# The first three chunks of a gated linear attention reordered on four engines, with throwaway products in TensorE's first waits

## The chip, the cores and the metric

The kernel runs on one core of a Trainium2 chip. Times are device microseconds of one execution, from launch to end. A profiled execution gives, beside its time, a trace of every instruction. "us" is microseconds. The engines are TensorE (PE in rows; its weight loads PEld), VectorE (DVE), ScalarE (ACT), GpSimd (POOL) and SyncE (SP), which here only issues DMAs.

## The reference

Three stages follow each other. The first is a recurrence over 768 time steps for 4 x 8 batches and heads of width 40, with exponential input and forget gates, which the kernel computes in chunks of 128 steps. The second sends each of the 3072 tokens to the expert with the largest logit out of 8 (two layers, 320 to 1024 to 320). The third is a soft mixture over 32 slots of 8 more experts.

```python
for t in range(S):
    m_new = np.maximum(f_gate[:, :, t] + m, i_gate[:, :, t])
    f_stab = np.exp(f_gate[:, :, t] + m - m_new)
    i_stab = np.exp(i_gate[:, :, t] - m_new)
    m = m_new
    C = f_stab[:, :, None, None] * C + i_stab[:, :, None, None] * np.einsum('bhd,bhe->bhde', vt, kt)
    n = f_stab[:, :, None] * n + i_stab[:, :, None] * kt
    h_tilde = np.einsum('bhde,bhe->bhd', C, qt)
    denom = np.maximum(np.abs(np.einsum('bhd,bhd->bh', n, qt)[:, :, None]), 1.0)
    y[:, :, t] = o * h_tilde / denom      # o: sigmoid of the output gate
# then for every token: gate_w * relu(x @ w1[e]) @ w2[e], with e the argmax of x @ w_gate
# then d = softmax over tokens, slots = d.T @ x, experts on slots, softmax over slots @ slot_out
```

## The kernel before

Every engine has its own instruction queue, written out by hand in program order; an instruction starts when those ahead of it on its engine have started and its waits on semaphores are met. Nothing reorders work between iterations, so the place of a call in an engine's loop is its place in time.

The attention is cut into 24 chunks (`NT`), six chunks of 128 steps for each of four batches, in the order `ORDER`: the first chunk of the batches 0 to 3, then the second of each, and so on. So chunks 0 to 3 have no state behind them (c = 0), and chunk 4 is the first that reads one. Each engine runs its part of chunk i in iteration i of its loop, or in one of the next:

- TensorE: `exponents(i)` (L1258, products at L1270) computes the exponents of the decays of all heads from split gate sums; `scores(i)` (L1274, L1282) the products of q and k; `outputs(i)` (L1285) the weighted scores times the values (L1300), from chunk 4 on also q times the state (L1294); `new_state(i)` (L1304, L1311) the chunk's part of the state; `x_transpose` (L1317) and `router` (L1333) the logits of the second stage. `gate_columns()` (L1342) transposes the gates' exponentials into columns of tokens (L1348) and spreads the decays at the chunks' ends (L1351). `keep_warm(n, bank)` (L1253) makes n products of 128x256 of the identity into a bank that nobody reads; in the trace each of them is two instructions.
- ScalarE: `decays(i)` (L684) turns the exponents into decays, two instructions of 128x512 (L690); `out_gate(i)` (L698, L700) makes 1 + exp(-o); `state_blocks(i)` (L710) copies the state for TensorE. Ahead of the loop it takes the exponentials of the gates (L753, L754) and splits them (L744 to L746).
- GpSimd: `mask_decays(i)` (L500) sets the decays above the diagonal to zero; `state_values(i)` (L514) scales the values for the state; `decay_state` (L521); `finish_x(i)` (L530) makes the chunk's result; `gate_times_den(i)` (L538, L539) multiplies the output gate by the denominator; `expand_gates(c)` (L548, L550) prepares the exponents of the four chunks of c, from chunk 4 on. At chunk 2 it also makes a set of constants (L599 to L611).
- VectorE: the scans over the gates (L892 to L925); `weigh(i)` (L955) multiplies scores by decays; `numerators(i)` (L968 to L972) and `denominators(i)` (L980) read the outputs; `gate_reciprocal(i)` (L946) is 1 over gate times denominator; `next_state(i)` (L990, L992) adds up the state. `rest_of_gates()` (L936 to L941), in iteration 1, ends with the decay columns in SBUF and signals `g_ready`, for which GpSimd's loop and the first `new_state` wait.
- SyncE: `load(i)` brings q and k (448 KB, L381) and k, v and o (484 KB, L382) of chunk i into one of three buffers, once the outputs, the gate and the new state of chunk i - 3 are done; `store` (L388) and a part of an expert's weights (L401 to L406) stand between the loads.

The decays lie in two buffers (`dec[i % 2]`), the weighted scores in two (`pr`), the gates in three (`eo`), and the banks of scores and of outputs are single, so `weigh(i)` frees the scores' banks for `scores(i + 1)`.

After the attention come the routing of tokens, the experts' tiles (TensorE, L1422 to L1450), and the soft mixture.

Of the kernel before, what the change touches and what calls it, by code (L numbers as in the profile page):

```python
# [46 lines left out]
def build(nc, i_gate, f_gate, qk_rows, kvo_rows, w_gate, phi, w1_main, w1_rest, w2, v1_main, v1_rest, v2, out):  # L47
# [7 lines left out]
    NT = B * C  # L55
# [16 lines left out]
    with ExitStack() as ctx:  # L72
# [401 lines left out]
        def _(pool):  # L474
# [103 lines left out]
            ch.step(g.memset(ph[KD[2][1]:P, 2, :], 0.0))  # L578
            ch.step(g.memset(ph[KD[2][1]:KD[2][1] + 1, 2, :], 1.0))
            pool.sem_inc(pads_ready, 1)  # L580
            pool.wait_ge(g_ready, 1)
            for i in range(NT + 2):
                c, b = ORDER[min(i, NT - 1)]
                if 1 < i < NT:
                    value_ones(i)
                if i < STATES:
                    state_values(i)
                    if c > 0:
                        decay_state(i)
                if i >= 2:  # L590
                    finish_x(i - 2)
                if 0 < i and i + 1 < NT:
                    mask_decays(i + 1)
                if 1 <= i <= NT:
                    gate_times_den(i - 1)
                if i < NT and b == 1 and c + 1 < C:
                    expand_gates(c + 1)
                if i == 2:
                    ch.step(g.memset(ones_bf[:, :], 1.0))  # L599
                    ch.step(g.memset(before_bf[:, :], 1.0))  # L600
                    ch.step(g.affine_select(out=before_bf[:, :], in_=before_bf[:, :], compare_op=ALU.is_gt, fill=0.0,
                                            base=0, pattern=[[1, P]], channel_multiplier=-1))
                    ch.step(g.iota(col_iota[:, :], pattern=[[1, P]], base=0, channel_multiplier=0, allow_small_or_imprecise_dtypes=True))
                    ch.step(g.iota(tile_iota[:, :], pattern=[[P, 32]], base=0, channel_multiplier=0, allow_small_or_imprecise_dtypes=True))
                    g.iota(token_tile[:, :], pattern=[[1, NT]], base=1, channel_multiplier=0, allow_small_or_imprecise_dtypes=True)
                    ch.step(g.tensor_copy(col_iota_bf[:, :], col_iota[:, :]))
                    g.iota(token_row[:, :], pattern=[[0, 1]], base=0, channel_multiplier=1, allow_small_or_imprecise_dtypes=True)
                    g.iota(no_token[:, :], pattern=[[P, TILES]], base=P * NT, channel_multiplier=1, allow_small_or_imprecise_dtypes=True)
                    g.memset(keep[:, :, :], 1.0)
                    ch.step(g.memset(tile_iota[:, 0:1], -1.0))  # L610
                    ch.step(g.memset(keep[:, :, 0:1], 0.0))  # L611
                    pool.sem_inc(consts, 1)
                if i >= STATES:
                    split_low_piece(i - STATES)
# [67 lines left out]
        def _(act):  # L682
# [66 lines left out]
            high_parts(FIRST)  # L749
            decays(0)  # L750
            decays(1)
            act.wait_ge(g_rest, 1)
            s.activation(gr, gr, ACT.Exp).then_inc(g_exp, 1)  # L753
            s.activation(gf, gG, ACT.Exp).then_inc(g_exp, 1)  # L754
            high_parts(REST)
            for i in range(NT + 3):
                if 0 < i and i + 1 < NT:
                    decays(i + 1)
                if i < NT:
                    out_gate(i)  # L760
                if 1 <= i <= STATES:
                    state_blocks(i - 1)
                if i >= 7 and (i - 3) % B == 0:
                    logit_rows((i - 3) // B - 1)
                if i >= 8 and (i - 3) % B == 1:
                    logits((i - 3) // B - 1)
                if i >= 3:
                    token_columns(i - 3)
                if 17 <= i < 17 + len(HIGH_PIECES):
                    high_piece(i - 17)  # L770
# [109 lines left out]
        def _(dve):  # L880
# [111 lines left out]
                    v_.tensor_copy(state[b], d).then_inc(state_ready, 1)  # L992

            for i in range(NT + 2):
                if i >= 2:
                    gate_reciprocal(i - 2)
                if i < NT:
                    weigh(i)
                if i == 0:
                    rest_of_sources()  # L1000
                if 1 <= i <= NT:
                    numerators(i - 1)
                    denominators(i - 1)
                if i == 1:
                    rest_of_gates()
                if 1 <= i <= STATES:
                    next_state(i - 1)
# [242 lines left out]
        def _(pe):  # L1250
            mm = nc.tensor.matmul
            tr = nc.tensor.transpose
            def keep_warm(n, free):  # L1253

                for _ in range(n):
                    mm(free[:, 0:2 * P], ident[:, :], ident[:, :].unsqueeze(1).broadcast_to([P, 2, P]), start=True, stop=True)
# [96 lines left out]
                last.then_inc(g_tr, 1)  # L1353

            pe.wait_ge(consts, 1)
            keep_warm(13, bank[6])
            exponents(0)
            for i in range(NT + 3):
                if i + 1 < NT:
                    exponents(i + 1)  # L1360
                if i < NT:
                    scores(i)
                if 1 <= i <= NT:
                    outputs(i - 1)
                if i == 1:
                    gate_columns()
                if 2 <= i <= STATES + 1:
                    pe.wait_ge(state_ready, i - 1)
                if i >= 7 and (i - 3) % B == 0:
# [312 lines left out]
```

## Time and profile before

| | us |
|---|---|
| median of three timed executions | 550.98 |
| lowest, highest | 549.76, 554.21 |
| the profiled execution | 553.9 |
| its span, first to last instruction | 552.2 |
| TensorE busy | 489.9 (89%) |
| GpSimd busy | 329.1 (60%) |
| VectorE busy | 285.8 (52%) |
| ScalarE busy | 197.1 (36%) |

The mean granted clock of TensorE over the span is 0.922 of 2.4 GHz. The engines work at the same time, so their busy times don't add up to the span. Busy time of matmuls is pipelined and its ends are modelled. In a time line, equal instructions that follow each other are one row with their count.

### The profile page before, as it was taken

What the parts mean: (1) busy time and instruction counts of PE and PEld (TensorE: products, weight loads), DVE (VectorE), ACT (ScalarE), POOL (GpSimd) and SP (SyncE); (2) the same over time, 40 slices, a digit from 0 to 9 for tenths busy, and PEclk for the clock granted to TensorE, in tenths of its full rate; (3) what the DMA queues carried; (4) which work ended last, traced back from release to release, by engine and by line L of the source; (5) the groups of instructions that cost most, each with busy time, mean ns of one, the idle gap of its engine ahead of it and who ended that gap; (6) DMA issues with size and microseconds to landing.
All of it is one profiled execution on the core that took longest, in us unless ns stands there. A gap on an engine that the chain in (4) does not pass through costs nothing.

```text
span 552.2 us, 11190 instructions
## 1 busy us (share of the span) xinstructions
PE 489.9 (89%) x3917; PEld 413.4 (75%) x3917; DVE 285.8 (52%) x588; ACT 197.1 (36%) x427; POOL 329.1 (60%) x303
## 2 busy tenths in 40 slices
PE   6798999999993159999999999999998999988963
PEld 4687898888782148989898988998897988872322
DVE  7767787767875857434344344344443443432114
ACT  2534464546632303233324242333332242421003
POOL 3587877778685056579896959693594335042000
PEclk9668999999986569999999999999999999997976
DMA  8049887978720033363463425240515760019928
GB/s 225 0 154 277 270 291 220 291 256 263 242 96 24 2 95 109 108 189 130 103 192 103 144 84 163 88 158 13 166 62 186 254 199 24 1 39 276 365 121 286
DMA packets 30260, 86.53 MB, mean 157 GB/s; under 512 B 4720, under 2 KB 15072, under 8 KB 28160
## 3 DMA queue, kind: packets, MB, share of 16 engines
q1 hardware_dynamic: 23408, 75.07, 42.6%
q0 software_dynamic: 2480, 5.59, 4.0%
q10 hardware_dynamic: 4320, 5.15, 2.7%
q8 instruction: 36, 0.59, 0.5%
q14 instruction: 16, 0.13, 0.1%
HBM read 72.67 MB, written 8.37 MB: 147 GB/s over the span
## 4 chain that ended last, share of the span: by engine, by line
PE 60%; DVE 13%; POOL 10%; issue 9%; DMA 4%; ACT 1%; SPq 1%; another core or an unknown queue 1%; DVEq 0%; POOLq 0%; ACTq 0%
PE bank L1439 7%; PE bank L1441 6%; PE bank L1440 6%; PE bank L1422 6%; PE bank L1423 5%; PE bank L1424 5%; PE bank L1450 4%; PE bank L1317 4%; DVE ys L955 3%; DMA arena<-in_moe_w_rows_dram 3%; PE bank L1425 3%; PE bank L1426 3%; POOL hb L539 3%; PE bank L1300 2%; PE bank L1566 1%
## 5 line engine op out<-in xcount | busy, mean ns | idle before, releaser
L1439 PE MATMUL bank<-W_high,h_high 128*128 x248 | 79.5, 321 | 0.7 <-DVE h_low L1176 0.7
L653 POOL TENSOR_TENSOR W_high<-W,ones 128x3072 fp32r<-128x3072 f32 (+1 forms) x12 | 58.6, 4884 | 31.6 <-PE bank L1441 31.6
L1440 PE MATMUL bank<-W_high,h_low 128*128 x248 | 76.6, 309 | 0.0
L1441 PE MATMUL bank<-W_low,h_high 128*128 x248 | 76.5, 309 | 0.0
L620 POOL TENSOR_TENSOR W_low<-W,W_high 128x3072 fp32r<-128x3072 f32 (+1 forms) x12 | 75.2, 6269 | 0.9
L946 DVE RECIPROCAL hb<-hb 128x320 f32<-128x320 f32 x24 | 51.7, 2153 | 30.7 <-POOL hb L539 30.7
L835 ACT ACTIVATE h_high<-bank 128x512 fp32r<-128x512 f32 x62 | 33.7, 596 | 90.6 <-PE bank L1450 84.7
L665 POOL DMA_INDIRECT combine_slots<-gates,back_i x31 | 29.9, 964 | 56.3 <-ACT gates L815 24.6
L1161 DVE TENSOR_SCALAR hb<-bank 128x512 f32<-128x512 f32 x31 | 21.4, 692 | 79.5 <-PE bank L1426 79.4
L1422 PE MATMUL bank<-W_high,x_high 128*128 x124 | 52.4, 423 | 3.2 <-DVE x_high L1156 3.2
L1300 PE MATMUL bank<-ys 128*128 128x123 f32 (+2 forms) x384 | 52.2, 296 | 0.0
L1300 PEld LDWEIGHTS bank<-ys 128*128 128x128 f32 x384 | 50.8, 213 | 0.7 <-issue 0.4
L1423 PE MATMUL bank<-W_high,x_low 128*128 x124 | 49.1, 396 | 0.0
L1424 PE MATMUL bank<-W_low,x_high 128*128 x124 | 49.0, 395 | 0.0
L1439 PEld LDWEIGHTS bank<-W_high,h_high 128*128 128x128 f32 x248 | 46.7, 188 | 2.4 <-issue 2.4
L1176 DVE TENSOR_TENSOR h_low<-bank,h_high 128x512 fp32r<-128x512 f32 x62 | 39.9, 686 | 14.7 <-ACT h_high L835 13.4
L1440 PEld LDWEIGHTS bank<-W_high,h_low 128*128 128x128 f32 x248 | 46.7, 188 | 0.0
L1441 PEld LDWEIGHTS bank<-W_low,h_high 128*128 128x128 f32 x248 | 46.6, 188 | 0.0
L637 POOL DMA_INDIRECT ys<-x_tokens,slot_i x29 | 30.9, 1065 | 21.7 <-DMA ys<-x_tokens,slot_i 16.7
L1102 DVE COPY yc<-pen 128x1 f32<-128x1 f32 x31 | 4.8, 154 | 65.7 <-PE bank L1441 63.2
L1317 PE MATMUL bank<-ident,xs 128*128 128x128 f32 x165 | 29.0, 285 | 9.6 <-POOL xs L530 4.9
L1282 PEld LDWEIGHTS bank<-ys 48*128 48x128 f32 x384 | 26.0, 204 | 15.3 <-issue 12.2
(269 smaller groups left out, 1051.5 us busy)
## 6 DMA issues: line engine op xcount, KB each, us to landing
ys<-in_kvo_rows_dram SPq DMA_DIRECT2D x24, 484.0 KB, 5.6
ys<-in_qk_columns_dram SPq DMA_DIRECT2D x24, 448.0 KB, 4.7
W<-in_moe_w_rows_dram SPq DMA_DIRECT2D x8, 1280.0 KB, 10.0
W<-in_moe_w_main_dram SPq DMA_DIRECT2D x8, 1024.0 KB, 6.1
W<-in_moe_w_rows_dram SPq DMA_DIRECT2D x8, 640.0 KB, 10.8
xs<-ys ACTq DMA_DIRECT2D x29, 160.0 KB
W<-in_moe_w_rest_dram SPq DMA_DIRECT2D x16, 256.0 KB, 6.8
W<-in_moe_w_main_dram SPq DMA_DIRECT2D x8, 512.0 KB
```

Of the source, the lines that this page charges most:

```text
L620: g.tensor_tensor(W_low[:, w], W[:, w], W_high[:, columns(e % 2, part_)].bitcast(F32), ALU.subtract).then_inc(w_split[part_], 1)
L653: g.tensor_tensor(W_high[:, columns(e % 2, part_)], w, ones[:, 0:1].broadcast_to(list(w.shape)), ALU.mult).then_inc(high_ready, 1)
L946: v_.reciprocal(eo[i % 3], eo[i % 3]).then_inc(recip_ready, 1)
L1176: v_.tensor_tensor(h_low[:, 4 * g:4 * g + 4, :], bank[2 + g][:, :].rearrange("p (k t) -> p k t", k=4), h_high[:, 4 * g:4 * g + 4, :].bitca ...
L1300: last = mm(bank[5][:, h * DA:z * DA], pr[i % 2][h % 2][:, h // 2, :], vt[i % 3][:, h:z, :].rearrange("p h d -> p (h d)"), start=True, sto ...
L1317: last = tr(dst[:, kk * P:(kk + 1) * P], src[:, kk * P:(kk + 1) * P], ident[:, :])
L1422: mm(dst, x_high[n][:, kk, :], high, start=(kk == 0), stop=False)
L1423: mm(dst, x_low[n][:, kk, :], high, start=False, stop=False)
L1424: mm(dst, x_high[n][:, kk, :], w1_at(W_low, slot, kk, half_, P), start=False, stop=False)
L1439: mm(dst, h_high[:, kk, :], high, start=(kk == 0), stop=False)
L1440: mm(dst, h_low[:, kk, :], high, start=False, stop=False)
L1441: last = mm(dst, h_high[:, kk, :], w2_at(W_low, slot, kk), start=False, stop=(kk == NF - 1))
```

## The change

TensorE's loop is unrolled for its first iterations. The new order is: 15 throwaway products (13 before), exponents 0, scores 0, exponents 1, two throwaways, exponents 2, two throwaways, scores 1, outputs 0, exponents 3, gate columns, scores 2, outputs 1, new state 0, new state 1, and from iteration 3 on the old loop. Before it was: exponents 0 and 1, scores 0, exponents 2, scores 1, outputs 0, gate columns, new state 0, exponents 3, scores 2, outputs 1, new state 1. ScalarE makes the decays of chunk 2 ahead of the gates' exponentials, GpSimd masks them ahead of its wait for `g_ready`, and VectorE's first reciprocal stands behind `weigh(2)`, no longer ahead of it.

```diff
--- before.py
+++ after.py
@@ -578,6 +578,7 @@
             ch.step(g.memset(ph[KD[2][1]:P, 2, :], 0.0))
             ch.step(g.memset(ph[KD[2][1]:KD[2][1] + 1, 2, :], 1.0))
             pool.sem_inc(pads_ready, 1)
+            mask_decays(2)
             pool.wait_ge(g_ready, 1)
             for i in range(NT + 2):
                 c, b = ORDER[min(i, NT - 1)]
@@ -589,7 +590,7 @@
                         decay_state(i)
                 if i >= 2:
                     finish_x(i - 2)
-                if 0 < i and i + 1 < NT:
+                if 1 < i and i + 1 < NT:
                     mask_decays(i + 1)
                 if 1 <= i <= NT:
                     gate_times_den(i - 1)
@@ -749,12 +750,13 @@
             high_parts(FIRST)
             decays(0)
             decays(1)
+            decays(2)
             act.wait_ge(g_rest, 1)
             s.activation(gr, gr, ACT.Exp).then_inc(g_exp, 1)
             s.activation(gf, gG, ACT.Exp).then_inc(g_exp, 1)
             high_parts(REST)
             for i in range(NT + 3):
-                if 0 < i and i + 1 < NT:
+                if 1 < i and i + 1 < NT:
                     decays(i + 1)
                 if i < NT:
                     out_gate(i)
@@ -992,10 +994,12 @@
                     v_.tensor_copy(state[b], d).then_inc(state_ready, 1)
 
             for i in range(NT + 2):
-                if i >= 2:
+                if i >= 3:
                     gate_reciprocal(i - 2)
                 if i < NT:
                     weigh(i)
+                if i == 2:
+                    gate_reciprocal(0)
                 if i == 0:
                     rest_of_sources()
                 if 1 <= i <= NT:
@@ -1353,17 +1357,26 @@
                 last.then_inc(g_tr, 1)
 
             pe.wait_ge(consts, 1)
-            keep_warm(13, bank[6])
+            keep_warm(15, bank[6])
             exponents(0)
-            for i in range(NT + 3):
-                if i + 1 < NT:
+            scores(0)
+            exponents(1)
+            keep_warm(2, bank[6])
+            exponents(2)
+            keep_warm(2, bank[6])
+            scores(1)
+            outputs(0)
+            exponents(3)
+            gate_columns()
+            scores(2)
+            outputs(1)
+            for i in range(1, NT + 3):
+                if i >= 3 and i + 1 < NT:
                     exponents(i + 1)
-                if i < NT:
+                if 3 <= i < NT:
                     scores(i)
-                if 1 <= i <= NT:
+                if 3 <= i <= NT:
                     outputs(i - 1)
-                if i == 1:
-                    gate_columns()
                 if 2 <= i <= STATES + 1:
                     pe.wait_ge(state_ready, i - 1)
                 if i >= 7 and (i - 3) % B == 0:
```

## Rows read from the trace of the kernel before

**Rows 1.** Chain of waits, 0 to 150 us: start us, us, what.

```profile
41.23 7.08 DMA ys<-in_qk_columns_dram
...
56.50 1.89 POOL exp_rows L548
```

**Rows 2.** Time line of TensorE: start, length, instructions, [idle before, releaser].

```profile
2.71 7.35 PE L1256 MATMUL bank<-ident 128*128 128x256 f32 x26 [2.71 <-POOLq L486]
...
13.14 1.19 PE L1270 MATMUL bank<-exp_rows,exp_cols 128*128 128x512 f32 x2 [1.26 <-ACT arena L690]
14.26 2.08 PE L1282 MATMUL bank<-ys 48*128 48x128 f32 x16
...
19.89 3.34 PE L1300 MATMUL bank<-ys 128*128 128x123 f32 x16
...
27.81 1.26 PE L1311 MATMUL bank<-ys 128*64 128x82 f32 x16 [2.66 <-POOL ys L514]
...
38.48 1.98 PE L1300 MATMUL bank<-ys 128*128 128x123 f32 x16
...
48.35 1.16 PE L1282 MATMUL bank<-ys 48*128 48x128 f32 x16 [1.65 <-DMA ys<-in_qk_columns_dram]
...
159.29 3.52 PE L1300 MATMUL bank<-ys 128*128 128x123 f32 x16
```

**Rows 3.** Time lines of ScalarE and of GpSimd, 0 to 70 us.

```profile
14.37 1.08 ACT L690 ACTIVATE arena<-bank 128x512 f32<-128x512 f32 x2 [1.37 <-PE bank L1270]
20.29 0.84 ACT L753 ACTIVATE gates<-gates 32x768 f32<-32x768 f32 x1 [4.84 <-DVE gates L925]
...
13.06 1.53 POOL L500 TENSOR_SCALAR_AFFINE_SELECT arena<-arena 128x1024 f32<-128x1024 f32 x1 [1.52 <-ACT arena L690]
...
26.93 1.43 POOL L514 TENSOR_TENSOR ys<-ys,gates 128x328 f32<-128x328 f32 x2 [5.61 <-DVE gates L941]
28.31 1.10 POOL L500 TENSOR_SCALAR_AFFINE_SELECT arena<-arena 128x1024 f32<-128x1024 f32 x1
...
36.63 0.24 POOL L538 TENSOR_SCALAR den<-den 128x8 f32<-128x8 f32 x1 [0.24 <-DVE den L980]
```

**Rows 4.** Time line of VectorE, 0 to 70 us.

```profile
11.97 0.81 DVE L918 TENSOR_TENSOR gates<-gates 32x640 f32<-32x640 f32 x1
...
13.56 2.38 DVE L920 TENSOR_TENSOR_SCAN gates<-gates 32x640 f32<-32x640 f32 x1
...
17.65 1.63 DVE L924 TENSOR_TENSOR gates<-gates 32x640 f32<-32x640 f32 x1
...
23.27 0.50 DVE L972 COPY ys<-bank 128x328 f32<-128x328 f32 x1 [1.81 <-PE bank L1300]
...
23.89 0.52 DVE L936 TENSOR_TENSOR sin_<-gates,ident 32x96 f32<-32x96 f32 x2
...
53.98 0.50 DVE L968 TENSOR_TENSOR ys<-bank,gates 128x328 f32<-128x328 f32 x1 [1.18 <-PE bank L1300]
```

**Rows 5.** By windows: busy us of each engine, granted clock, DMA share, GB/s.

```profile
9.05:12.46 3.41, 1.74 (x7) 0.85 (x5) 3.30 (x5) 0.55 (x2) 0.12 (x1) 1.00 1.03 266
12.46:22.70 10.24, 9.17 (x49) 7.41 (x50) 8.42 (x9) 4.03 (x8) 7.65 (x16) 0.50 0.08 18
22.70:26.10 3.40, 2.07 (x21) 1.75 (x20) 2.74 (x6) 3.32 (x7) 0.00 (x0) 0.99 0.00 0
26.10:36.30 10.20, 8.49 (x58) 7.49 (x60) 4.81 (x7) 3.28 (x8) 8.93 (x11) 0.50 0.30 96
...
50.00:53.40 3.40, 3.40 (x19) 3.40 (x18) 2.80 (x3) 1.74 (x4) 2.92 (x5) 0.51 1.06 294
...
149.00:152.40 3.40, 2.76 (x27) 2.19 (x28) 3.37 (x5) 3.37 (x7) 3.37 (x4) 1.00 0.55 188
...
155.80:159.25 3.45, 2.19 (x26) 1.92 (x25) 2.38 (x6) 1.43 (x3) 2.98 (x6) 1.00 0.15 52
```

**Rows 6.** Time line of SyncE's DMA issues, 0 to 70 us.

```profile
36.89 0.32 SPq L381 DMA_DIRECT2D ys<-in_qk_columns_dram  x1
```

## The prediction

> **What bounds the kernel now.** I read four kinds of view, in this order. The line of busy times names TensorE as the busiest engine, but that is a mean over several stages, and the change touches the first of them alone: the 24 chunks of the attention, in fact their first 50 us. The chain of waits [rows 1] says what a gain there has to shorten: it runs over GpSimd's wait for the decay columns and TensorE's products of chunks 0 to 2, then a load of 7.08 us for chunk 5 and the outputs of chunk 4, and from the numerators of chunk 4 on it changes only between VectorE and GpSimd; GpSimd's expanded gates (L548) are on it at 56.50. The time lines of the engines [rows 2 to 4] show the same stretch in detail. The view by windows [rows 5] gives TensorE's granted clock: 2.4 GHz (1.00) to 12.46 us, 1.2 GHz (0.50) to 22.7, 2.4 to 26.1, 1.2 to 36.3, and once more 1.2 from 50.0 to 53.4. The price of the lower level is in TensorE's time line: the outputs of a chunk (16 products) take 3.34 us at 19.89 and 1.98 at 38.48, its scores 2.08 us at 14.26 and 1.16 at 48.35 [rows 2].
>
> Since the chain repeats with GpSimd and VectorE from 56.50 us on, whatever reaches that point earlier should pass unchanged to the end: later stages wait for the attention's last chunk, and their loads are released by counters of the same work.
>
> **The change part by part.** Chunks are numbered from 0; times are those of the new order, worked out with durations at 2.4 GHz first.
>
> *Two more throwaway products ahead of the first wait.* 26 instructions, which are 13 products, took 7.35 us [rows 2], 0.57 us each; two more take 1.13 us of the 1.08 between 10.06 and the exponents at 11.14. Cost 0 to 0.05; I take 0.
>
> *Scores 0 ahead of exponents 1.* TensorE waited 1.26 us for ScalarE's first decays up to 13.14 [rows 2]; the 1.16 us of scores fit in. They need a load issued in the first 2 us, which scores 0 had long had at 14.26. Cost 0.
>
> *Throwaways behind exponents 1 and 2.* Exponents 1 run from 13.14 to 13.85 (half of their 1.19 us and the start of a product), two throwaways to 15.0; exponents 2 need the decays of chunk 1, a pair of 1.08 us on ScalarE [rows 3], at 15.0. The next two, to 16.9, stand in front of scores 1, which wait for weigh 0; that cannot start before VectorE's scan ends (13.56 + 2.38 = 15.94 [rows 4]) and takes 1.3, to 17.3. All four are hidden. If the clock has fallen, each pair costs more than the wait that it fills (rival 2).
>
> *Scores 1 and outputs 0 follow.* Scores 1 run 17.35 to 18.5, outputs 0 to 20.4 (before, to 23.23). VectorE: weigh 0 to 17.3, the sources to 19.9 (before, from 17.65 until ScalarE was released at 20.29, 2.6 us [rows 3, 4]), weigh 1 to 21.2, numerators and denominators 0 to 21.9, without the 1.81 us that it waited for outputs 0 [rows 4]. ScalarE's two exponentials of the gates (0.84 us each [rows 3]) end at 21.6, so VectorE goes on at once with L936. From there to GpSimd's start before took 26.93 - 23.89 = 3.04 us [rows 3, 4]: 21.9 + 3.0 = 24.9. TensorE's gate columns fit in between. **Gain at the decay columns: 26.9 - 24.9 = 2.0 us.**
>
> *Decays of chunk 2 earlier.* ScalarE makes them once weigh 0 has freed the buffer, 17.3 to 18.4, ahead of the exponentials that can't start before 19.9: hidden by 1.5 us. GpSimd's mask of 1.10 us stood at 28.31, ahead of the gate products and the expanded gates of chunk 1 on its queue [rows 3]; it moves into the wait of 5.61 us before 26.93. **Gain 1.1 us.** But it then runs at 21.3 to 22.4, beside L936 on VectorE, and the rows show a price for such pairs: L924, started at 17.65 beside a mask, took 1.63 us, L918, of the same shape, 0.81 [rows 4]; the mask at 13.06 took 1.53 us, the one at 28.31 1.10 [rows 3]. Bounds: 0 where they miss each other, 1.1 (a whole mask) where VectorE has just missed it; I take **0.5 us lost**, from L936's start at 21.9 to the mask's end at 22.4.
>
> The Trainium skill has a rule for this (SBUF — State Buffer, "Who interferes with whom"): a VectorE instruction with two inputs in SBUF and a GpSimd instruction that reads SBUF hold each other up for the whole instruction. It speaks against taking GpSimd's idle time as free; with that time free the sum below would be 4.5 us, not 4.0.
>
> *New state 0 behind outputs 1, and scores 2 ahead of both.* Scores 2 end at 24.0, outputs 1 at 26.0; new state 0 needs GpSimd's product at 26.2 (24.9, 0.5 of the mask, 0.75 of the product) in any case. Cover 0.2 us. New state 1, which stood behind scores 2 and outputs 1, comes near 28, and with it the load of chunk 4, issued at 36.89 before [rows 6].
>
> *Reciprocal 0 behind weigh 2.* Weigh 2 starts when state 0 is copied, near 27.5; reciprocal 0 would have waited for GpSimd until 28 and ends near 31. GpSimd wants it for x of chunk 0 only after expanding the gates, near 31.7. Cost 0, cover 0.7. The 0.24 us that GpSimd waited for VectorE's denominators 1 at 36.63 [rows 3] go too, since these are there at 31.5: **0.2 us gained.**
>
> *From there on* all of VectorE and GpSimd lies 2.0 + 1.1 - 0.5 + 0.2 = 2.8 us earlier. In chunk 4, before, numerators waited 1.18 us for outputs 4 [rows 4], because scores 5 had waited 1.65 for their load to 48.35 [rows 2] and the clock was at 1.2 GHz behind that [rows 5]. That load took 7.08 us [rows 1] as the load of chunk 4, a store and 1 MB of weights had been issued in the 4.3 us ahead of it (36.89 to 41.23). Chunk 4's is now issued some 8 us earlier and chunk 5's near 38; even 7.1 us would end at 45.2, when weigh 4 lets scores 5 start. **1.2 us gained**, 0 if the DMA queue is as full as before.
>
> **Sum:** 2.0 + 1.1 - 0.5 + 0.2 + 1.2 = 4.0 us. Against the profiled execution (553.9 us, a span of 552.2 and 1.7 around it) that gives 549.9. That execution is 2.9 us above the median of the timed ones, 550.98; nothing in the sum is proportional to the total, so it is taken off the median: **547.0 us**.
>
> **The clock.** All this takes 2.4 GHz up to about 26 us. Before its falls TensorE was busy 1.74 of 3.41 us (9.05 to 12.46), 2.07 of 3.40 (22.7 to 26.1) and 2.19 of 3.45 (155.8 to 159.25); with 2.76 of 3.40 (149.0 to 152.4) it kept its clock [rows 5]. For the new order I count, in three equal lengths from 12.46 to 22.7, about 2.8, 2.8 and 2.6 us: nearest the row that kept it, though not by much. Behind 28 TensorE is idle until the gates are expanded near 31, and I expect a fall there without a cost: outputs 2, at 3.34 us, end near 37.5, and numerators 2 stand behind weigh 3 on VectorE, near 38.3.
>
> **Rivals.** (1) *The clock falls between 16 and 23 us.* If before scores 2, these and outputs 1 take 0.92 + 1.36 us more, 1.0 of which the covers above hide: 1.3 lost, 548.3. If before outputs 0 already, the decay columns gain little, and some 3 us are lost: 550. For it: idle time stays before 17.35 and around the gate columns. (2) *The throwaways do harm*, the case on the slower side: the clock falls at 12.5 as before, which the little idle time left between 11.9 and 13.1 decides. A pair then takes twice 0.85 us (a product took 0.57 on the mean of a stretch whose first rows were slower; bounds 0.57 and twice that, I take the middle), exponents 2 start at 16.0, scores 1 at 18.9 and not at 17.88; outputs 0 end 1.1 us later than before, and exponents 3, gate columns, scores 2 and outputs 1 follow at the low clock to 32.5. New state 0, which ended at 29.07 [rows 2], ends 4.5 us later; state 0 holds up weigh 2 and reciprocal 0 on VectorE, x 0 comes 2.8 us late, and 1.2 come back at chunk 4: 552.6. Against it: scores 0 fill most of that idle time. (3) *More than the sum.* A fall at 159.25 made outputs near the attention's end last 3.52 us instead of 1.92 on the chain [rows 2]; it followed a stretch of 2.19 busy us in 3.45, and a shifted run may miss it: 1.5 more, 545.5 or below. (4) *The gain is given back*, in the load of chunk 5 or in the weight loads of the last stage: 549 to 551. Against it: the load's new place leaves it the 7 us that it had.
>
> **How the numbers follow.** Forecast (545.5 to 548) 0.47; rival 1 0.17; rival 2 0.07; rival 3 0.19; rival 4 0.10. The range from 543.8 to 551.0 leaves out rival 2 and the far ends of the others. A measurement of this kernel can tell about 1%, 5.5 us, from no change. Faster by over 1% is below 545.5: most of rival 3 and an edge of the forecast, 0.25. Slower by over 1% is above 556.5, beyond the price of rival 2: 0.04. The rest, 0.71, is within 1%.
>
> **What would show it.** Right: the clock at 1.00 across 12.5 and up to 26; GpSimd's first L514 near 25.4; chunk 4's load issued near 28; scores 5 without a wait for a load; numerators 4 (L968) without idle time; L548 at 52.5, not 56.50, and the same 4.0 us between the two runs up to 150. Wrong: 0.50 at 13 or at 20; the first L514 later than 26; L936 and the mask beside it at their old lengths.

## The result, and the profile after

| | before | after |
|---|---|---|
| median of the timed runs | 550.92 us (11 runs, 548.21 to 554.3) | 548.48 us (11 runs, 545.41 to 549.73) |
| ratio | 1 | 0.9958 [0.9938, 0.9979] |
| profiled execution, its span | 553.9, 552.2 us | 548.5, 546.7 us |
| mean granted clock of TensorE | 0.922 | 0.942 |

The change makes the kernel 0.4% faster, 2.4 us of the 4.0 that were forecast. The range and the sign held; the size did not. 548.48 us lies just outside the forecast's own bracket (545.5 to 548), beside the 548.3 of rival 1, so the range held by the room that it left for the rivals. Two executions of the kernel before, of 701 and 2582 us, are left out of the ratios of e1 to e4 below.

First TensorE's granted clock, in the view by windows (window, its length, busy us of PE, PEld, DVE, ACT and POOL with instructions, clock, DMA share, GB/s):

```profile
9.05:12.46 3.41, 3.41 (x18) 2.94 (x16) 3.30 (x5) 0.00 (x0) 0.12 (x1) 1.00 0.95 265
12.46:22.70 10.24, 9.03 (x77) 7.04 (x76) 9.07 (x14) 5.80 (x10) 7.93 (x17) 1.00 0.01 2
22.70:26.10 3.40, 3.40 (x37) 3.18 (x36) 2.82 (x4) 2.79 (x6) 1.06 (x2) 1.00 0.00 0
26.10:36.30 10.20, 6.68 (x68) 5.77 (x66) 5.56 (x8) 5.41 (x12) 9.40 (x17) 0.83 0.80 243
108.00:114.00 6.00, 6.00 (x34) 5.78 (x30) 3.29 (x3) 1.44 (x4) 4.24 (x8) 0.50 0.73 265
```

The four windows of [rows 5] that stood at 1.00, 0.50, 0.99 and 0.50 stand at 1.00, 1.00, 1.00 and 0.83. TensorE was busy 3.41 of 3.41 us ahead of 12.46, where it had been 1.74. The fall comes only at 32.5 us. The last line is a window that [rows 5] does not have, at 1.2 GHz for all of its six microseconds, and it matters below.

TensorE's time line, where outputs 0 (L1304) and scores 5 and 15 (L1286) are to be found:

```profile
2.70 9.64 PE L1260 MATMUL bank<-ident 128*128 128x256 f32 x30 [2.70 <-POOLq L486]
...
14.08 0.70 PE L1274 MATMUL bank<-exp_rows,exp_cols 128*128 128x512 f32 x2 [0.17 <-ACT arena L691]
...
18.63 1.98 PE L1304 MATMUL bank<-ys 128*128 128x123 f32 x16
...
45.03 1.16 PE L1286 MATMUL bank<-ys 48*128 48x128 f32 x16 [1.81 <-DVE ys L957]
```

```profile
107.18 1.73 PE L1286 MATMUL bank<-ys 48*128 48x128 f32 x16 [1.72 <-DMA ys<-in_qk_columns_dram]
108.84 2.00 PE L1298 MATMUL bank<-blocks_low,ys 112*128 112x123 f32 x8
110.63 3.55 PE L1304 MATMUL bank<-ys 128*128 128x123 f32 x16
```

Outputs 0 run at 18.63 instead of 19.89, at the high clock. Scores 5 wait for VectorE and no longer for a load, which was 1.65 us in [rows 2]. Scores 15 wait 1.72 us for theirs, and what follows up to 114.4 us is at the low clock: outputs 14 take 3.55 us, where outputs at 54.22 take 1.92.

GpSimd's time line, with the mask (L500), the decay columns' first reader (L514) and the expanded gates (L548) of chunks 1, 4, 12 and 16, which are the milestones of this study:

```profile
14.00 1.92 POOL L500 TENSOR_SCALAR_AFFINE_SELECT arena<-arena 128x1024 f32<-128x1024 f32 x1 [3.93 <-ACT arena L691]
...
22.18 1.13 POOL L500 TENSOR_SCALAR_AFFINE_SELECT arena<-arena 128x1024 f32<-128x1024 f32 x1 [0.16 <-POOL ph L579]
25.65 1.43 POOL L514 TENSOR_TENSOR ys<-ys,gates 128x328 f32<-128x328 f32 x2 [2.34 <-ACT hb L701]
...
28.17 1.89 POOL L548 TENSOR_TENSOR exp_rows<-split_gates_r,head_of 64x1024 fp32r<-64x1024 f32 x1
...
53.18 1.89 POOL L548 TENSOR_TENSOR exp_rows<-split_gates_r,head_of 64x1024 fp32r<-64x1024 f32 x1
...
101.66 1.89 POOL L548 TENSOR_TENSOR exp_rows<-split_gates_r,head_of 64x1024 fp32r<-64x1024 f32 x1
...
128.82 1.89 POOL L548 TENSOR_TENSOR exp_rows<-split_gates_r,head_of 64x1024 fp32r<-64x1024 f32 x1
```

And VectorE's, with the scan (L922), weigh 0 (L957), the gate rows (L906) that were L904 before, and numerators 4 (L970):

```profile
13.54 1.47 DVE L922 TENSOR_TENSOR_SCAN gates<-gates 32x640 f32<-32x640 f32 x1
16.05 1.29 DVE L957 TENSOR_TENSOR ys<-bank,arena 128x512 f32<-128x512 f32 x2 [1.04 <-POOL arena L500]
...
22.42 1.56 DVE L906 TENSOR_TENSOR split_gates_r<-gates,split_gates_r 32x640 f32<-32x640 f32 x1
...
50.66 0.50 DVE L970 TENSOR_TENSOR ys<-bank,gates 128x328 f32<-128x328 f32 x1 [0.51 <-PE bank L1304]
```

The decay columns are ready at 25.65 (25.4 forecast; 26.93 before, [rows 3]), L548 of chunk 4 comes at 53.18 (52.5 forecast; 56.50 before, [rows 1]). So the lead is 3.3 us at chunk 4 and 3.40 at chunk 12 (105.06 before). At chunk 16 it is 0.8:

```profile
129.64 1.89 POOL L548 TENSOR_TENSOR exp_rows<-split_gates_r,head_of 64x1024 fp32r<-64x1024 f32 x1
```

The chain of waits of after names what stands between:

```profile
98.59 8.55 DMA ys<-in_qk_columns_dram
...
107.18 1.73 PE bank L1286 x16
...
110.84 3.34 PE bank L1304 x16
```

The load of chunk 15, issued at 98.59, takes 8.55 us. SyncE's issues show what is ahead of it on the queue, the weights of an expert's second layer (L406, 1280 KB):

```profile
94.39 0.43 SPq L406 DMA_DIRECT2D W<-in_moe_w_rows_dram  x1
98.59 0.33 SPq L381 DMA_DIRECT2D ys<-in_qk_columns_dram  x1
```

### The profile page after: what moved, and what is told of

It is laid out like the page before. It is cut to its first block, busy times and chain, and to the rows that moved or that the text cites. A ratio compares the mean times of both kernels' runs of the same rounds, so it can differ in the third digit from the quotient of the medians.

```text
span 546.7 us, 11214 instructions
## 1 busy us (share of the span) xinstructions
PE 486.0 (89%) x3929; PEld 410.7 (75%) x3929; DVE 285.4 (52%) x588; ACT 196.5 (36%) x427; POOL 329.2 (60%) x303
## 4 chain that ended last, share of the span: by engine, by line
PE 64%; DVE 11%; POOL 10%; issue 6%; DMA 4%; ACT 2%; SPq 1%; DVEq 0%; POOLq 0%; ACTq 0%
PE bank L1452 7%; PE bank L1454 7%; PE bank L1453 7%; PE bank L1435 6%; PE bank L1436 5%; PE bank L1437 5%; PE bank L1463 5%; PE bank L1321 4%; DVE ys L957 3%; PE bank L1438 3%; PE bank L1439 3%; DMA arena<-in_moe_w_rows_dram 3%; POOL hb L539 2%; PE bank L1304 2%; PE bank L1260 2%
## 5 line engine op out<-in xcount | busy, mean ns | idle before, releaser
L948 DVE RECIPROCAL hb<-hb 128x320 f32<-128x320 f32 x24 | 51.7, 2152 | 32.0 <-POOL hb L539 32.0
L1304 PE MATMUL bank<-ys 128*128 128x123 f32 (+2 forms) x384 | 49.8, 287 | 0.0
L1304 PEld LDWEIGHTS bank<-ys 128*128 128x128 f32 x384 | 48.5, 205 | 0.6 <-issue 0.2
L716 ACT ACTIVATE x_high<-bank 128x384 fp32r<-128x384 f32 x31 | 15.2, 491 | 55.6 <-PE bank L1321 55.6
```

What stands on the lines that cost most here:

```text
L948: v_.reciprocal(eo[i % 3], eo[i % 3]).then_inc(recip_ready, 1)
L1304: last = mm(bank[5][:, h * DA:z * DA], pr[i % 2][h % 2][:, h // 2, :], vt[i % 3][:, h:z, :].rearrange("p h d -> p (h d)"), start=True, sto ...
```

## The experiments

All carry a ratio to the kernel before, timed beside them on the same chip, with its 95% interval, and the milestones of one trace. The median of before was 550.61 us beside e1 to e4, 550.38 beside e5 to e8 and 551.36 beside e9 to e12, so kernels of different groups are compared by their ratios. "Lead" is L548 of that chunk against the first trace of before (chunk 4 at 56.50, chunk 16 at 129.64).

| kernel | ratio | median us | first L514 | L548, chunk 4 | L548, chunk 16 | experts' first product |
|---|---|---|---|---|---|---|
| before | 1 | 550.9 | 26.93 | 56.50 | 129.64 | 200.58 |
| before again (e10) | 0.9987 [0.996, 1.0013] | 550.95 | 25.16 | 54.94 | 128.00 | 198.91 |
| after | 0.9958 [0.9938, 0.9979] | 548.48 | 25.65 | 53.18 | 128.82 | 199.70 |
| after again (e5) | 0.9956 [0.9936, 0.9976] | 547.79 | 25.39 | 52.38 | 125.41 | 196.30 |
| order alone (e1) | 0.9981 [0.9956, 1.0006] | 549.34 | 26.59 | 53.52 | 128.85 | 199.51 |
| throwaways alone (e2) | 0.9937 [0.9914, 0.996] | 548.05 | 24.90 | 52.91 | 126.61 | 197.28 |
| after, half loads (e3) | 0.9945 [0.9916, 0.9975] | 547.88 | 25.39 | 52.39 | 125.47 | 196.38 |
| before, half loads (e4) | 0.9991 [0.9967, 1.0016] | 550.21 | 26.93 | 56.78 | 129.86 | 200.51 |
| e3, mask late (e6) | 0.9952 [0.9928, 0.9976] | 547.74 | 24.90 | 52.89 | 125.91 | 196.80 |
| e3, mask early (e7) | 0.9923 [0.9892, 0.9953] | 545.91 | 24.92 | 52.48 | 125.56 | 196.20 |
| e3, old order on TensorE (e8) | 0.9951 [0.9931, 0.9972] | 548.21 | 25.65 | 52.58 | 125.60 | 196.50 |
| e7, more throwaways (e9) | 0.991 [0.9877, 0.9942] | 546.71 | 24.65 | 52.38 | 125.43 | 196.36 |
| after, mask early (e11) | 0.9903 [0.987, 0.9936] | 545.97 | 24.78 | 52.31 | 125.99 | 197.17 |
| after, throwaways at 15 (e12) | 0.993 [0.9909, 0.995] | 547.58 | 25.37 | 52.37 | 126.32 | 197.21 |

**The two parts by themselves.** The order without a single new product:

```diff
 after, TensorE
-            keep_warm(15, bank[6])
+            keep_warm(13, bank[6])
...
             exponents(1)
-            keep_warm(2, bank[6])
             exponents(2)
-            keep_warm(2, bank[6])
```

> The changed kernel with the 13 throwaway products of before and without the two pairs: the new order alone. If the gain needs TensorE's clock (my theory), the clock falls at about 12.5 us, outputs 0 and 1 take 3.3 us each, GpSimd's first L514 starts after 27 us and not at 25.65, the expanded gates of chunk 4 (L548, 53.18 with the change and 56.50 before) at 55 to 57, and the time is within 1 us of before. If the order alone does it (rival), L514 stays at 25 to 26 and the time is that of the changed kernel, 2.4 us below before.

And the throwaways in the old order on all engines:

```diff
 before, TensorE
-            keep_warm(13, bank[6])
+            keep_warm(15, bank[6])
             exponents(0)
+            keep_warm(2, bank[6])
...
                     gate_columns()
+                    keep_warm(4, bank[2])
```

> The kernel before in its old order, with 15 throwaway products at the start, two behind exponents 0 and four behind the gate columns, where TensorE stands still. If the clock is what counts, it stays at 2.4 GHz up to about 30 us, outputs 0 end 1.4 us earlier, GpSimd's first L514 comes near 25.5, L548 of chunk 4 some 1.5 to 2.5 us before 56.50, and the time is 1 to 2 us below before. If the order is what counts, L548 moves by less than 0.5 us and the time not at all.

TensorE's time line and a row of VectorE's (numerators 0) of the order alone, and then TensorE's of the throwaways alone:

```profile
17.38 2.08 PE L1286 MATMUL bank<-ys 48*128 48x128 f32 x16 [1.23 <-DVE ys L957]
19.39 3.49 PE L1304 MATMUL bank<-ys 128*128 128x123 f32 x16
```

```profile
22.92 0.50 DVE L974 COPY ys<-bank 128x328 f32<-128x328 f32 x1 [1.86 <-PE bank L1304]
```

```profile
18.57 1.98 PE L1300 MATMUL bank<-ys 128*128 128x123 f32 x16
```

Without the throwaways the clock still falls, at 15.8, with 1.23 us of idle time ahead of scores 1, and outputs 0 take 3.49 us where with them they take 1.98. The decay columns show it, 26.59 against 24.90; in neither does the mask of chunk 2 run beside VectorE's gate rows. But at chunk 4 the order alone leads by 2.98 us, the throwaways alone by 3.59, and both together by 3.32 and 4.12 (two traces). The parts do not add up, since each ends the wait for the load of chunk 5: from L548 of chunk 1 to that of chunk 4 it takes 25.99 us before, 24.41 with the order alone, 24.43 with the throwaways alone. The wait for outputs 0 is ended by the throwaways only; with the order alone VectorE still waits 1.86 us for them. Both expectations missed the size: the order alone was to bring L548 of chunk 4 to 55 at the earliest (53.52), and the throwaways alone were to lead by 1.5 to 2.5 us (3.59). In time the throwaways are worth 0.6% by themselves; for the order alone, 0.2%, the interval holds 1. Its trace fits that: its clock falls at 107.9 too, and at the experts' first product its lead is 1.1 us, against 3.3 with the throwaways alone.

**Where the lead went at chunk 15.** Halving the DMA ahead of the load of chunk 15, on after and on before:

```diff
-            return 16 + 64 * n
+            return 16 + 80 * n
...
-                if 2 in parts:
-                    sp.dma_start(W[:, ds(base + W1N, W2N)], expert(w2, "a p d -> (a p) d")).then_inc(weights_in, 16)
+                for x in range(2):
+                    if 2 + x in parts:
+                        sp.dma_start(W[:, ds(base + W1N + x * (W2N // 2), W2N // 2)],
+                                     expert(w2, "a p d -> (a p) d")[:, x * (W2N // 2):(x + 1) * (W2N // 2)]).then_inc(weights_in, 16)
...
+                if i % 2 == 1 and 9 <= i <= 21 and (i - 5) // 2 % 3 == 2:
+                    e = (i - 5) // 6
+                    load_expert(e, e, e, parts=(3,))
```

> The changed kernel with each expert's second-layer weights (1280 KB in one DMA, ahead of the load of chunk 15) brought in two halves with a chunk's load between them. My theory of what took back 2.6 us of 3.4 in the changed kernel's trace is that scores 15 waited 1.72 us for their load, behind those weights, and that the clock then fell. If so, scores 15 wait less than 0.5 us, the clock stays up past 107 us, the lead of 3.4 us at L548 of chunks 4, 8 and 12 is still there at that of chunk 16 (before 129.64), and the time is 1 to 2.5 us below the changed kernel's, about 546.5. If that wait was a chance of one execution (rival), the time is the changed kernel's, 548.5 within 0.5.

> The same halves in the kernel before, as a control. There scores 15 waited 0.65 us for their load without holding up the chain. If the halves only remove what holds back the changed kernel, the time is that of before, 550.9 within 0.7; if the weights' loads cost both kernels the same, it is 1 to 2 us below before.

In e3 scores 15 no longer wait for a load, the clock keeps 2.4 GHz there, and the lead at chunk 16 is 4.17 us. Before with half loads stays where it was (129.86; 0.9991), so the load, for which its scores 15 waited 0.65 us, cost it nothing. But then after ran again, unchanged:

> The changed kernel once more, unedited, beside the three kernels that differ from it. My theory is that the wait of scores 15 for their load (1.72 us in its first trace) and the fall of the clock behind it belong to it, since the load is no earlier while the chunks are. Then both show again: a wait above 1 us, L548 of chunk 16 near 128.8, its lead on before shrunk to about 1 us. If it was chance: no such wait, L548 near 126. Time 0.993 to 0.998 of before either way.

Time line of TensorE and window of this run:

```profile
106.19 1.16 PE L1286 MATMUL bank<-ys 48*128 48x128 f32 x16 [1.52 <-DMA ys<-in_qk_columns_dram]
```

```profile
108.00:114.00 6.00, 6.00 (x84) 5.22 (x84) 4.63 (x7) 1.41 (x5) 4.43 (x8) 1.00 0.77 255
```

Scores 15 wait 1.52 us, nearly as long as in the first trace (1.72), but the clock does not fall, and the lead at chunk 16 is 4.23 us. So the wait alone costs almost nothing. In the first trace the wait and the fall behind it took 2.6 us (lead 3.40 at chunk 12, 0.82 at chunk 16).

The other traces with whole loads bear this out. In all of them but the first of before scores 15 wait about as long, and what the stretch costs goes with the fall, not with the wait:

| trace | scores 15 wait, us | low clock behind it | L548 of chunk 12 to that of 16, us |
|---|---|---|---|
| after | 1.72 | 107.6 to 114.4 | 27.16 |
| order alone (e1) | 1.40 | 107.9 to 114.8 | 26.83 |
| throwaways alone (e2) | 1.31 | 107.5 to 110.9 | 25.18 |
| after, mask early (e11) | 1.27 | 107.0 to 110.4 | 25.17 |
| after again (e5) | 1.52 | none | 24.54 |
| before again (e10) | 1.37 | none | 24.54 |
| before | 0.65 | none | 24.58 |

The six traces with half loads have no such fall and take 24.53 to 24.56 us. So four of the six traces in which scores 15 waited over 1.2 us lost 0.6 to 2.6 us here. The timed gain of e3 over after, 0.9945 against 0.9958, lies within the intervals all the same.

If the fall is the cost, products in the wait should prevent it:

```diff
 after, TensorE's loop, ahead of scores(i)
+                if i == 15:
+                    pe.wait_ge(o_read, i - 1)
+                    keep_warm(6, bank[6])
```

> The changed kernel with six throwaway products ahead of scores 15, behind numerators 13, where TensorE waits for the load. In the first trace of the changed kernel the clock fell there (107.5 to 114.3) and the lead of 3.4 us shrank to 0.8; in e5 the same wait of 1.5 us brought no fall and the lead stayed at 4.2. If such a fall takes place in many of the executions that are timed, it is gone here and the time is 0.5 to 1.5 us below the changed kernel's (0.9956 of before); if it is rare, the time stays at 0.9956 within 0.001.

```profile
105.05 2.86 PE L1260 MATMUL bank<-ident 128*128 128x256 f32 x12 [0.38 <-DVE ys L972]
107.84 1.16 PE L1286 MATMUL bank<-ys 48*128 48x128 f32 x16
```

The clock stays up, but the twelve instructions (six products) end at 107.91, not at the 106.2 at which the load would have let scores 15 go. L548 of chunk 16 comes at 126.32, 0.9 us behind e5 and 2.5 ahead of the first trace of after. The ratio, 0.993, is the better of the two by 0.26%, and the intervals overlap. Together with the table, the fall is shown as the cause of what the first trace lost there; how often it comes in the timed runs is not.

**The mask of chunk 2.** At its old place (late), and ahead of the memsets (early), both on e3:

```diff
 late: GpSimd, ahead of the wait for g_ready; and in its loop
-            mask_decays(2)
...
-                if 1 < i and i + 1 < NT:
+                if 0 < i and i + 1 < NT:
 early: GpSimd
             mask_decays(1)
+            mask_decays(2)
             for n in range(B):
...
             pool.sem_inc(pads_ready, 1)
-            mask_decays(2)
```

> The kernel with half loads (e3), with the mask of chunk 2 back where it was before, behind GpSimd's wait for the decay columns. By my sum this gives up 1.1 us and wins back the 0.5 to 0.75 us that the mask's neighbour L904 (now L906, 1.56 us beside the mask, 0.82 in e2 without it) lost: the first L514 comes 0.7 us earlier than in e3 (near 24.7), L548 of chunk 1 some 0.4 us later (28.3), and the time is 0.4 us above e3's, which 5 rounds may not tell. If the mask's collision costs as much as the mask (rival), L548 does not move.

> The kernel with half loads (e3), with the mask of chunk 2 right behind that of chunk 1, ahead of GpSimd's memsets, which read nothing and should not hold up VectorE. If two readers of SBUF hold each other up, L906 is back at 0.82 us, the first L514 at about 24.8, L548 of chunk 1 at 27.2 (27.91 in e3) and that of chunk 4 at 51.7 (52.39). Rival: the collision only moves to L927 or weigh 1, which run at that time, and L548 stays within 0.2 us of e3.

> The changed kernel with only the mask of chunk 2 moved right behind that of chunk 1, loads whole as they were. It tells how much of e7 is the mask: L548 of chunk 1 at 27.2 to 27.5 as in e7; scores 15 wait 1.3 to 1.7 us for their load again. If the half loads matter for the time, it is 0.5 us or more above e7's (0.9923 of before); if the mask does it, the same 0.992 to 0.993.

VectorE's gate rows with the mask early (L911, the L906 of after), and GpSimd's two masks and the first reader of the decay columns in the same kernel:

```profile
22.43 0.81 DVE L911 TENSOR_TENSOR split_gates_r<-gates,split_gates_r 32x640 f32<-32x640 f32 x1
```

```profile
17.76 3.33 POOL L505 TENSOR_SCALAR_AFFINE_SELECT arena<-arena 128x1024 f32<-128x1024 f32 x2
...
24.92 1.43 POOL L519 TENSOR_TENSOR ys<-ys,gates 128x328 f32<-128x328 f32 x2 [1.13 <-DVE gates L948]
```

The operation that takes 1.56 us beside the mask takes 0.81 without it, and 0.82 in e6; the mask itself takes 1.13 beside it and 1.10 alone [rows 3]. So the overlap costs 0.74 us where 0.5 was assumed, and VectorE pays it. The decay columns come at 24.90 (late) or 24.92 (early), 25.39 in e3. L548 of chunk 1 starts at 28.49 with the mask late, 27.91 in e3 and 27.44 early. With the rule of the Trainium skill (SBUF — State Buffer, "Who interferes with whom"), that a VectorE instruction with two inputs in SBUF contends with a GpSimd instruction that reads SBUF, the trace of after agrees in that the VectorE operation is held up, for most of the 0.89 us of overlap (22.42 to 23.31). That GpSimd's side is held up too, these two operations don't show, but the other masks do: the two at 17.76 in e7 take 3.33 us where two alone would take 2.20, in a stretch where GpSimd has the time.

By chunk 4 the 0.47 us of e7 are gone, however: its clock falls at 45.7, numerators wait for outputs 4, and L548 comes at 52.48 against 52.39, not at the 51.7 expected. e11 has the same fall and comes at 52.31. The kernel with the mask late, forecast 0.4 us above e3, has 0.9952 against 0.9945, which tells nothing. All the same the three kernels with the early mask are the fastest by time: 0.9923, 0.991, 0.9903, against 0.9945 and 0.9956 without it. Each has six timed runs. The intervals of e7 and e3 overlap; those of e11 and after don't, by 0.0002. The traces account for 0.5 us at most, the ratios differ by 0.2 to 0.55%, 1.2 to 3 us; this difference stays open. The half loads are not behind it, since e11 has whole loads and the lowest ratio of all.

**TensorE's order by itself.** Everything of e3 but the order on TensorE and the move of reciprocal 0 on VectorE: e2, half loads, and the decays and the mask of chunk 2 early. The last lines of the edit stand twice, in the loops of GpSimd and ScalarE.

```diff
 before with the throwaways of e2 and the half loads of e3
+            mask_decays(2)
...
+            decays(2)
...
-                if 0 < i and i + 1 < NT:
+                if 1 < i and i + 1 < NT:
```

> Half loads, the throwaways of e2, TensorE's and VectorE's order of before, and the change's order on ScalarE and GpSimd. It tells whether TensorE's new order adds anything once the clock stays up. My forecast by e2's trace: no. L548 of chunk 4 within 0.4 us of e3's 52.39 and a time within 0.3% of e3's. If the order counts (the load of chunk 4 issued 8 us earlier, state 0 ahead of weigh 2), L548 comes 0.5 to 1.5 us later than in e3.

L548 at 52.58 in chunk 4 (e3: 52.39) and 125.60 in chunk 16 (125.47), 0.9951 against 0.9945. With the throwaways in place the new order on TensorE gives nothing that can be measured. Against e2 this kernel gives the cleanest price of the mask's move: the gate rows start at 22.43 and 22.41 in the two, the decay columns come at 25.65 and 24.90, L548 of chunk 1 at 28.17 and 28.48.

**More of the same.** Eight more throwaway products ahead of exponents 4 and six ahead of scores 5, on e7:

```diff
+                if i == 3:
+                    keep_warm(8, bank[6])
                 if i >= 3 and i + 1 < NT:
                     exponents(i + 1)
+                if i == 5:
+                    keep_warm(6, bank[6])
```

> The fastest version so far (e7: half loads, the mask of chunk 2 right behind that of chunk 1) with throwaway products in two more waits of TensorE: eight ahead of exponents 4, where it stood still for 2.36 us, and six ahead of scores 5 (1.84 us). In e7 the clock fell at 32 and at 45.5, and numerators 4 came late behind the second fall (GpSimd waited 1.03 us for the denominators, 0.43 in e5 and e6). If that fall cost it, the clock stays up to 165 us, L548 of chunk 4 comes 0.5 to 0.6 us earlier (51.9, 52.48 in e7) and the time falls by about 0.5 us. If the products get in the way (rival), exponents 4 or scores 5 start later and L548 moves back.

```profile
29.39 3.72 PE L1265 MATMUL bank<-ident 128*128 128x256 f32 x16
```

```profile
31.99 0.81 POOL L535 TENSOR_TENSOR xs<-ys,hb 128x320 f32<-128x320 f32 x1 [0.75 <-DVE hb L953]
```

Up to chunk 16 the clock falls in one place alone (24.1 to 27.5), and L548 of chunk 4 comes at 52.38, no earlier than in e5, which had two falls, and not at the 51.9 expected. 0.991 against e7's 0.9923 is no difference. The fall at 24.1 stands ahead of the new throwaways and is what took the lead: it makes outputs 1 and so new state 0 late, and GpSimd waits 0.75 us for reciprocal 0. At L548 of chunk 1 e9 was 0.74 us ahead of e5 (27.17 and 27.91); from this wait on both run alike. So here the second fall of e5, from 30.5 to 37.4, which the new throwaways keep off, had cost nothing.

**Before again.** What the same kernel does in another execution:

> The kernel before once more, for a second trace of it beside that of e4. Its first trace had three stalls of VectorE of 1.5 to 2.5 us at 416, 461 and 484 us that no other trace shows. If these were chance, the time from the first product of the experts (200.58 us) to the first of the soft experts (503.01) is 299.5 to 301.5 us and not 302.4, the front is that of the first trace (L548 at 30.5, 56.5 to 56.8, 80.8 to 81.0), and the span is 548 to 550 us.

```profile
9.05:12.46 3.41, 1.66 (x7) 0.77 (x5) 3.30 (x5) 0.57 (x2) 0.12 (x1) 1.00 1.03 274
12.46:22.70 10.24, 7.75 (x63) 6.58 (x64) 9.63 (x14) 4.41 (x8) 8.10 (x16) 0.83 0.07 12
```

```profile
25.16 1.43 POOL L514 TENSOR_TENSOR ys<-ys,gates 128x328 f32<-128x328 f32 x2 [3.42 <-DVE gates L941]
...
54.94 1.89 POOL L548 TENSOR_TENSOR exp_rows<-split_gates_r,head_of 64x1024 fp32r<-64x1024 f32 x1
```

```profile
45.73 1.39 PE L1282 MATMUL bank<-ys 48*128 48x128 f32 x16 [1.61 <-DVE ys L955]
...
48.84 3.55 PE L1300 MATMUL bank<-ys 128*128 128x123 f32 x16
```

TensorE is as idle ahead of 12.46 as in [rows 5] (1.66 of 3.41 us, and 1.74), yet its clock falls at 19.2 and not at 12.5. The decay columns are 1.8 us earlier, L548 of chunk 4 is 1.6. Scores 5 do not wait for their load here; instead the clock falls at 46.5, outputs 4 take 3.55 us, and numerators 4 wait 1.57 for them. The expectation was that the front would be that of the first trace; in e4, before with half loads, it is (26.93 and 56.78), here it is not. The timing is that of the same kernel: 0.9987 [0.996, 1.0013].

## Why the prediction was right, and where its sum was too large

**The mechanism held.** In the first trace the clock stood at 1.00 across 12.5 and 26, the decay columns came at 25.65 (25.4), the load of chunk 4 was issued at 28.61 (28) and that of chunk 5 at 37.33 (38), scores 5 had no load to wait for, and L548 of chunk 4 came at 53.18, in after again at 52.38 (52.5). Two of the marks failed in part: in after again the clock fell at 23.7 already, without a cost, and in the first trace numerators 4 still waited, 0.51 us, behind a fall of the clock at 46.

**The step that failed is "whatever reaches that point earlier should pass unchanged to the end".** It passed up to chunk 12 and was lost in part at chunk 15, in the load and the fall of the clock behind it: 2.6 us of 3.4 in the first trace of after, nothing in the second, 0.6 to 2.3 in three other kernels that are as early at chunk 4 and have whole loads (e1, e2, e11). Rival 4, that the gain is given back in a load, so came true in another place than named. Where the experts start, the two traces of before stand at 200.58 and 198.91, those of after at 199.70 and 196.30; the means differ by 1.75 us, and from the attention's chunk 16 to there all four take 70.9 us. That is near the 2.4 timed, though two traces a side are too few to make it a proof.

**The reference of the sum** was the other weak step. It read: "nothing in the sum is proportional to the total, so it is taken off the median". The terms, however, came from one execution. The three traces with the front of before (before, e4, e10) put L548 of chunk 4 at 56.50, 56.78 and 54.94, 56.07 on the mean; four traces with the change's front (after, e3, e5, e12) at 53.18, 52.39, 52.38 and 52.37, 52.58 on the mean. The lead is 3.5 us, not 4.0, and between e10 and e5 it is only 2.6. The term that depends on it most is the 2.0 us at the decay columns: these came at 26.93 in the first trace of before and at 25.16 in e10, so that 25.39 to 25.65 is a gain of 1.3 to 1.5 against the one and none against the other. How many of the timed executions of before had the quick front isn't known. The slow front is not what put the first execution 2.9 us above the median: e4's trace has it too, and its execution took 550.55 us.

**The mask's loss** was sized too small: 0.75 us (25.65 in e8, 24.90 in e2) for the 0.5 forecast. The gain of 1.1 that it stands against held: L548 follows L514 by 2.52 us in after and by 3.58 in before. Of the 0.6 us that were to be left, e8 and e2 show 0.3 (28.17 and 28.48).

**The opening throwaways** cost "0 to 0.05" in one trace and not in the other: exponents 0, which in before started at 11.14, start at 11.99 in the first trace of after, where 15 products took 9.64 us, and at 11.12 in after again, where they took 8.67. Mask 0, made at 13.06 before [rows 3], then starts at 14.00. Most of that is covered, because VectorE's scan and the mask hold each other up and the later of the two ends at 15.9 either way: weigh 0, which now waits 1.04 us for the mask, started at 16.05, 0.1 us behind the forecast. The decay columns came 0.26 us later than in after again (25.65 and 25.39), as they did in e8 against e3. So this term was not 0 but up to 0.26.

**The load of chunk 5** was sized right against the first trace, 1.2 and 0.2 us: from L548 of chunk 1 to that of chunk 4 before takes 25.99 us, after again 24.47; the first trace of after takes 25.01, with its fall at 46. But e10 takes 26.20 without a wait for that load, by its fall at 46.5. So this loss of before has two causes, and neither is in every execution.

**Rival 1** was not in the traces of after. Its dearer case, a fall ahead of outputs 0, is e1's (15.8): the decay columns gained little there, 0.3 us, as it said, but L548 of chunk 4 came only 1.1 us behind e5's, not 3. In e3, e5 and e12 the clock fell just behind the rival's span, at 23.6 to 24.3, in scores 2 or outputs 1, for 3.4 us, and their L548 of chunk 4 is at 52.37 to 52.39. That fall has cover, unless the front is earlier still (0.75 us in e9); at 45.6 to 46.2, ahead of numerators 4, one of 3.4 us cost 0.5 to 0.6 (after, e7, e11: 25.00 to 25.04 us from L548 of chunk 1 to that of chunk 4, against 24.47). Rival 2, harm, was in no trace: the throwaways alone kept the clock up to 39 us. Rival 3's fall at 159.3 is indeed gone in after, but its 1.5 us were not there to be had: from L548 of chunk 16 to the experts' first product it takes 70.88 us without that fall and 70.94 with it.

**The last part of the kernel** hides the rest. VectorE in the first trace of before had three idle stretches that no other trace shows, put down to "remote":

```profile
419.50 0.55 DVE L1148 SCALAR_TENSOR_TENSOR sin_<-sin_,stat,bank 128x321 f32<-128x321 f32 x1 [1.90 <-remote]
422.52 0.15 DVE L1102 COPY yc<-pen 128x1 f32<-128x1 f32 x1 [2.48 <-remote]
...
459.43 0.55 DVE L1148 SCALAR_TENSOR_TENSOR sin_<-sin_,stat,bank 128x321 f32<-128x321 f32 x1 [2.62 <-remote]
```

From the experts' first product to the soft experts' first it took 302.4 us there, and 299.5 to 301.5 in the others. From the experts' first product to the end it took 351.6 us there, 350.3 in e10, 348.3 in e4, 347.0 in after and 348.9 in after again. This scatter is as large as the effect, and a reason that no single pair of traces (552.2 and 546.7 us of span, 5.5 apart) may be taken as the result (2.4).

## What to carry to other kernels

Before a sum is made against a profiled execution, ask whether its expensive moments are the kernel's or that execution's: a fall of the clock after much idle time comes early in one run and late in the next, so terms that stand on it need a second trace of the same kernel. A lead in the front is not yet a gain at the end: look for the next load that the earlier work will have to wait for. Where two edits end the same wait, it is one gain; try the cheaper alone (here the throwaways, which by themselves gave all that could be measured). And when work is moved into an idle stretch of one engine, look at what the neighbour runs at that time: the same mask a few microseconds earlier, ahead of the memsets and no longer beside VectorE's gate rows, cost VectorE nothing (decay columns at 24.92 with it, 24.90 without).

## What the runs showed of the hardware

- The same kernel's clock fell at 12.5 us in one execution and at 19.2 in another, after nearly the same busy time of TensorE (1.74 and 1.66 of 3.41 us).
- A wait of 1.72 us on TensorE was followed by a fall of 6.8 us in one execution, and a wait of 1.52 in the same place by none in another execution of the same kernel. In other kernels waits of 1.40, 1.31 and 1.27 us there were followed by falls of 6.8, 3.4 and 3.4 us.
- VectorE's scan and GpSimd's mask hold each other up, and most of it falls on the one that starts second: the scan took 2.38 us and the mask 1.53 when the mask began first (13.06 and 13.56, [rows 3, 4]), and 1.47 and 1.92 when the scan did (13.54 and 14.00). The second ended at 15.9 us either way. A mask alone takes 1.10; no run has the scan alone.
- A throwaway product (128x256) takes 0.46 to 0.51 us at 2.4 GHz: two, in four instructions, 1.02 us at 14.61 in after, and eight in a row 3.72 us at 29.39 in e9.
